# Attention-only lead-in, odd steps: the turning of phi placed behind the product with v, row scales ahead of phi's scaling, head 2's q and k asked for earlier

**Trace summary.** The page is one execution under the profiler, slowest core; times in us unless marked ns, Lnnn a source line. Parts: engine busy times, 40 slices in busy tenths (PEclk is TensorE's granted clock), DMA queues, the critical chain, the costliest instruction groups (busy, mean ns, idle before and its releaser), DMA issues.

```text
span 1148.8 us, 21924 instructions
## 1 busy us (share of the span) xinstructions
PE 1099.7 (96%) x6928; PEld 1020.3 (89%) x6928; DVE 580.5 (51%) x1313; ACT 560.8 (49%) x1259; POOL 496.9 (43%) x517
## 2 busy tenths in 40 slices
PE   4998999998999998999999999999999999999998
PEld 3677999998999998999999999899999999999996
DVE  5987656756756757756734333532323232232321
ACT  5777666675766676666753333222323232232322
POOL 5889557655756655656643444993000000000000
PEclk8999999999999999999999999899999999999999
DMA  7542432442343343343222233440000000000000
GB/s 177 138 116 51 124 99 72 115 107 61 92 114 89 99 109 87 90 117 90 57 65 74 83 82 83 125 124 28 27 0 27 0 27 0 0 27 0 27 0 27
DMA packets 100195, 81.36 MB, mean 71 GB/s; under 512 B 7729, under 2 KB 85553, under 8 KB 100145
## 3 DMA queue, kind: packets, MB, share of 16 engines
q1 hardware_dynamic: 100144, 80.77, 26.4%
HBM read 76.03 MB, written 4.72 MB: 70 GB/s over the span
## 4 chain that ended last, share of the span: by engine, by line
PE 81%; DVE 5%; issue 4%; DMA 3%; ACT 3%; POOL 1%; SPq 1%; DVEq 0%; ACTq 0%; POOLq 0%
PE ps L595 77%; DMA stage<-w_val 3%; PE ps L636 3%; PE ps L650 1%; DVE q_s L1125 1%; ACT pt_hi L913 1%; DVE Y L1348 1%; ACT prob L956 1%; SPq L355 1%; DVE prob L1209 1%; POOL prob L522 1%; DVE phi L1191 0%; DMA stage<-w_gate 0%; DVE znorm_e L1181 0%; DVE znorm L1179 0%
## 5 line engine op out<-in xcount | busy, mean ns | idle before, releaser
L595 PE MATMUL ps<-x_hi,WG 128*128 128x288 f32 x1536 | 326.2, 299 | 12.8 <-DVE Y L1348 11.7
L595 PEld LDWEIGHTS ps<-x_hi,WG 128*128 128x128 f32 x1536 | 252.4, 188 | 17.0 <-DVE pt_lo L1157 9.9
L595 PE MATMUL ps<-x_lo,WG 128*128 128x288 f32 x768 | 226.8, 295 | 0.0
L595 PE MATMUL ps<-c_hi,W 128*128 128x384 f32 x768 | 213.4, 340 | 2.9 <-DVE c_lo L1360 2.9
L509 POOL TENSOR_TENSOR WG<-stage,WG 128x512 fp32r<-128x512 f32 x96 | 129.1, 1363 | 125.1 <-ACT WG L941 125.1
L595 PE MATMUL ps<-W,g_hi 128*128 128x512 f32 x576 | 179.0, 391 | 0.0
L595 PE MATMUL ps<-h_hi,WO 128*128 128x288 f32 x768 | 166.2, 299 | 5.6 <-DVE Y L1348 5.6
L1365 DVE SCALAR_TENSOR_TENSOR g_raw<-g_raw,ps 128x384 f32<-128x384 f32 x96 | 53.2, 554 | 222.0 <-ACT g_raw L1101 222.0
L1101 ACT ACTIVATE g_raw<-ps 128x384 f32<-128x384 f32 x96 | 47.3, 492 | 212.3 <-PE ps L595 212.3
L595 PEld LDWEIGHTS ps<-c_hi,W 128*128 128x128 f32 x768 | 142.0, 190 | 8.0 <-DVE c_lo L1360 4.3
L522 POOL TENSOR_SCALAR prob<-prob,rscale 128x128 f32<-128x128 f32 (+4 forms) x160 | 109.1, 701 | 91.2 <-DVE rscale L1169 91.2
(11 more groups left out here) (104 smaller groups left out, 1829.6 us busy)
## 6 DMA issues: line engine op xcount, KB each, us to landing
stage<-w_out SPq DMA_DIRECT2D x64, 256.0 KB, 2.8
qk_st<-qk_t SPq DMA_DIRECT2D x54, 288.0 KB, 4.3
stage<-w_gate SPq DMA_DIRECT2D x48, 256.0 KB, 3.2
stage<-w_val SPq DMA_DIRECT2D x48, 256.0 KB, 3.0
out<-y_out SPq DMA_DIRECT2D x6, 768.0 KB, 3.5
qn_st<-q_n SPq DMA_DIRECT2D x16, 256.0 KB, 3.1
stage<-w_in SPq DMA_DIRECT2D x16, 256.0 KB, 2.7
v_st<-v_n SPq DMA_DIRECT2D x12, 256.0 KB, 2.7
```

Source lines behind the costliest of these rows:

```text
L595: return pe.matmul(o, l, r, start=start, stop=stop, skip_group_check=True)
```

**Timings so far.**

| What | us |
|---|---|
| median of 3 runs | 1146.13 (1146.13 to 1151.61) |
| the profiled execution's own time | 1150.61 |
| its span in the trace | 1148.8 |
| TensorE matmul busy over the span | 1099.7 (96%) |
| VectorE busy | 580.5 (51%) |
| ScalarE busy | 560.8 (49%) |
| GpSimd busy | 496.9 (43%) |

**Reference program.**

```python
scores = np.where(causal, -1000000000.0, scale * np.matmul(q, k.transpose(0, 1, 3, 2)))
a = np.exp(scores - scores.max(-1, keepdims=True))
a /= a.sum(-1, keepdims=True) + 1e-09
local = np.matmul(a, v)
q_p = np.where(q > 0, q, np.exp(q) - 1.0) + 1.0
mem_out = np.einsum('bhsd,bhde->bhse', q_p, M_prev) / (np.einsum('bhsd,bhd->bhs', q_p, z_prev)[..., None] + 1e-06)
g = 1.0 / (1.0 + np.exp(-beta))[None, :, None, None]
x = g * mem_out + (1 - g) * local            # heads side by side: (2304, 512)
x = (1.0 / (1.0 + np.exp(-(x @ w_gate))) * (x @ w_val)) @ w_out
h = x @ w_in
out = (h * np.clip(h + 3.0, 0.0, 6.0) / 6.0) @ w_out2
```

**Change tried.** In odd steps of the lead-in TensorE turns phi's first four tiles after the scores of tile 3 and the product with v, and no longer ahead of them; ScalarE and (in the last odd step) VectorE move them one place later. VectorE computes the row scales ahead of phi's scaling. In step (0, 1) the mask of tile 1 comes ahead of the phi scales. SyncE asks for head 2's q and k ahead of the first v, the memory matrix and the first three weight blocks; those weight blocks are asked for a step later, and every one of the six first blocks is split one step later.

```diff
         def first_block(n, p):
-            k = 2 * n + p - 1
+            k = 2 * n + p - 2
             return k if 0 <= k < GV else None
...
                 load_qk(u + 2)
+                if u == 0:
+                    for j in two:
+                        load_m_first(0, j)
+                    load_tiles(v_first[0], v_n, 0, ld_v_first[0])
+                if u == 1:
+                    for k in range(NST):
+                        stage_block(0, 0, k)
...
             load_phi(0)
-            stage_block(0, 0, 0)
-            load_tiles(v_first[0], v_n, 0, ld_v_first[0])
-            for j in two:
-                load_m_first(0, j)
-            for k in range(1, NST):
-                stage_block(0, 0, k)
             walk(sp, lead, step)
...  TensorE, lead, p == 1
                     v_tiles(0)
                     v_tiles(1)
-                    turn_phi(n, 0, None)
                     scores(n, p, 3)
                     v_tiles(2)
                     v_tiles(3, 4)
+                    turn_phi(n, 0, None)
                     turned_tile(0)
...  ScalarE, lead, p == 1, n < FIRST
                     cut_q(n + 1, 0)
-                    move_phi(n, 0)
                     exp_tile(n, p, 2)
                     if old:
                         x_high(n - 1, 1)
+                    move_phi(n, 0)
                     move_tile(n, 0, 0)
...  ScalarE, lead, p == 1, n == FIRST
-                    move_hi(n, p, "phi", 0, None)
                     exp_tile(n, p, 2)
                     x_high(n - 1, 1)
+                    move_hi(n, p, "phi", 0, None)
...  VectorE, lead, p == 0
                     mask_tile(n, 1, 0)
+                    if n == 0:
+                        mask_tile(n, 1, 1)
                     phi_scales(n)
...  VectorE, lead, p == 1, n < FIRST
-                    mask_tile(n, p, 1)
+                    if n >= 1:
+                        mask_tile(n, p, 1)
+                    row_scales(n, p)
                     phi_scaled(n)
-                    row_scales(n, p)
                     mask_tile(n, p, 2)
...  VectorE, lead, p == 1, n == FIRST
                     mask_tile(n, p, 1)
+                    row_scales(n, p)
                     phi_scaled(n)
-                    row_scales(n, p)
                     mask_tile(n, p, 2)
                     low_q(n + 1, 0)
                     mask_tile(n, p, 3)
+                    x_rest(n - 1, 1)
                     move_lo(n, p, "phi", 0, None)
-                    x_rest(n - 1, 1)
```

**Effect.** About level: a run takes 0.3% less time than it did.

Over 20 runs each, the changed kernel takes 1144.88 us (1142.40 to 1148.63) and the kernel before 1148.03 us (1145.09 to 1151.61): 3.15 us less, ratio 0.997 with a 95% interval of 0.996 to 0.998. In a later comparison the same two kernels stood at 1145.42 against 1147.41 us (10 and 19 runs, ratio 0.9982, 0.9968 to 0.9996). It is a real gain, of 0.2 to 0.4% by the first comparison and of 0.04 to 0.32% by the second.

What follows compares the result with a forecast made beforehand. TensorE, 96% busy, was taken as the limit over the whole span, with VectorE about as full in the lead-in. The terms 3.3 + 2.4 - 0.3 = 5.4 us gave 1140.7 us, range 1136.5 to 1145.5 us.

Steps and rivals of the forecast that it cites:

- the same three terms: Lead-in: step (0, 1) gains 3.3 us, steps 3, 5 and 7 together 2.4, the sixth weight block costs 0.3.
- The start: Step (0, 1): load first, weight block out, scaling some 3.5 us earlier; VectorE's own list lets about 3.3 us through.
- The odd steps: Steps 3, 5, 7: VectorE's idle time is won, not TensorE's whole 7.4 us phi wait; 0.8 us each.
- The gate that the step named: Step (2, 1): tile 4's scores start straight after VectorE's mask of tile 3, so TensorE meets that gate later; no size.
- The sixth weight block: Moves to step 7, where GpSimd also clears part of Y; charged as a 0.3 us loss.

**Why the prediction was partly wrong.**

The kernel became 3.15 us faster (1148.03 to 1144.88 us, ratio 0.997), and the main cause is that the first steps of the lead-in start earlier: GpSimd no longer waits 2.46 us for head 2's k in step 1, nor splits a weight block there (1.79 us), before it scales the rows. With the start alone changed (head 2's q and k loaded first, the weight blocks a step later) the kernel took 1144.38 us against 1147.62, ratio 0.9979 (0.9968 to 0.999). With the order of the odd steps alone changed it took 1145.70 us, ratio 0.999 (0.9979 to 1.0). In the traces the start gives about 2.2 us by step 2, the order makes each later pair of steps shorter (1.75 us together), and 0.8 us go back for a weight block that GpSimd now splits in a fuller step.

The forecast was 5.4 us, from the same three terms. The direction was right and all three sizes were too favourable. That the terms come to just 3.15 us, the measured gain, is luck. In the traces (two of the changed kernel, three of the kernel before) the changed kernel is 3.7 us ahead at step 9, but only 0.8 us at step 10, since TensorE's clock falls between the two. The spans differ by 2.3 us, so the other 1.5 us come behind step 10, where no code was changed and where the eleven traces differ by 7 us with the time at a reduced clock.

**The start, forecast at 3.3 us, was over-sized.** The step was: with head 2's q and k loaded first and no weight block in step 1, GpSimd can scale the rows 3.5 us earlier and VectorE's own list lets 3.3 us through. GpSimd did scale 3.3 us earlier (18.57 us for 21.87 in the first traces), but VectorE's list let only 2.4 us through: its mask of the last score tile (tile 4, 128x576) in step 1 went from 24.91 to 22.54 us. The gate was now the scaled phi, for which TensorE waited 2.44 us. In three traces of the kernel before, the tile-4 mask of step 2 starts at 32.91, 33.77 and 33.03 us (mean 33.24). In the six traces with the new start and GpSimd's old order in step 1, it starts at 30.89, 30.06, 30.14, 31.41, 32.56 and 31.10 us (mean 31.03; four of the six have the new order too): 2.2 us earlier. Two things took the rest. The earlier k lets GpSimd's split of it fall upon VectorE's small operations on the memory norm: an addition on 128x10 numbers took 1.15 us in the changed kernel, and 0.17 us once GpSimd was made to scale the rows first, which brought the first turned tile from 20.05 to 19.08 us. And TensorE left its lower clock at different times: its 12 transposes of step 1 took 1.41 us with the start alone changed and 2.20 us in the changed kernel, with the same work.

The Trainium skill, page "SBUF — State Buffer", section "Who interferes with whom", says that VectorE and GpSimd share a pair of ports, which the one that issues first holds for a whole instruction, and that a tensor_scalar of VectorE, in its 2-port modes, can contend for it while a tensor_reduce on trn2 never does. The traces agree: the addition is held until GpSimd's operation ends (15.90 plus 1.41 against 16.19 plus 1.15), and the reduce just ahead of it took 0.81 us beside GpSimd's split of k, and 0.81 us too in the run where GpSimd did not split k there.

**The odd steps, forecast at 0.8 us each for steps 3, 5 and 7, gave 0.63, 0.63 and 0.46 us.** The step was that not TensorE's wait for phi (7.4 us in five steps) but VectorE's idle time is what can be won, and nothing in step 9. With the order alone the pairs of steps fell from 17.50, 18.01 and 17.73 to 16.87, 17.38 and 17.27 us, and step 9 by 0.03. So the whole wait was indeed not to be had, and the term was 0.7 us too large (2.4 against 1.7). The gate that the step named was wrong, though. It took the scores of tile 4 to wait for VectorE's mask of tile 3. In step 5 of the changed kernel they start at 56.44 us, ahead of that mask (56.62): they wait for the mask of tile 2, as each tile's scores wait for the mask two tiles back, and what tile 3's mask holds up are the first scores of the next head, by 0.26 us. That wait and one of 0.32 us before the transposes are about what took the rest of the 1.19 us that TensorE had waited for phi in step 5. Over that pair TensorE is busy 16.7 us in both kernels, of 18.01 us before and of 17.38 in the changed one, and the chain of waits there, from 42 to 59 us, is TensorE's own work but for 0.67 us. Step 7 had least to give: phi's scaling was not held up by GpSimd there in the kernel before (0.81 us, and 1.62 in step 5), and TensorE had waited only 0.40 us for it.

**The sixth weight block, charged at 0.3 us, cost 0.8 us.** It was seen that it moves to step 7, but not what it would lie upon. With it, steps 7 and 8 took 18.50 us where they had taken 17.73 (old order), and 18.08 where they took 17.27 without it (new order). The forecast had GpSimd's clearing of Y in mind, but that stays in step 7 when the block is moved, and the two steps are then short. What the block lies upon is a VectorE operation. In the old order this is phi's scaling, 1.61 us for 0.81. In the new order the row scales come ahead of it, and it is their first operation: 0.98 us for an addition that takes 0.16 us alone. Putting the block into step 6 left steps 7 and 8 at 18.09 us, since GpSimd's split of k then lay on the same addition; two blocks in step 3 brought them to 17.28 us and made the pair with step 3 0.74 us longer. So the 0.8 us are the price of the block behind step 1, in each of the three places tried. Against its size this is the term that failed most.

**The starting level.** The forecast time, 1140.7 us, was worked out from a median of 1146.13 us over three runs; over 20 runs it was 1148.03. The forecast saving of 5.4 us from there would have been 1142.6 us. Of the 4.2 us between the forecast 1140.7 and the measured 1144.88, 1.9 are the starting level and 2.3 the saving.

What is shown: the price of the block and the gain of the order in the steps of the lead-in, and the addition held up in step 1, each by a run that changed that alone. Not shown is that the order adds to the kernel's time what it gives in the lead-in: with the start alone the kernel took 1144.38 us, no more than with both. What is only seen beside it: TensorE's clock fell near 98 us in both traces of the changed kernel and lengthened steps 9 to 10 from 20.54 to 23.54 and 23.26 us. That is nearly what the lead-in had won. The fall stood in five of six traces with the new order, in one of two with the start alone and in none of three of the kernel before, which met falls at other times. Whether the change brings it about stays open.

**What to carry to other kernels.**

When a load or an operation is made earlier, ask what the engine that receives it will then do, and beside which operation of its neighbour: here GpSimd's work moved on top of VectorE's smallest operations, and 0.16 us became 0.98 to 1.24. A wait of 7.4 us on one engine is worth only what the next gate leaves; measure the period of the step (0.63 us of 18.01) and not the wait. Work taken from a waiting stretch is not free later: here the moved block cost 0.7 to 0.8 us in each of three places. Before naming a gate, look up which instruction's wait it is: the scores that started 0.35 us behind a mask had not waited for it.

**What the runs showed of the hardware.**

- The length of a pair of steps, from step 2 to step 8, repeated within 0.05 us over two to six traces with the same code in it, with one exception of 0.26 us, while the times of single runs of one kernel spread over 6 us. These steps can be judged by such marks to 0.1 us where the time of the kernel resolves about 1 us.
- The record of the granted clock can be wrong at the start. The changed kernel's window says 1.00 (clock ahead of the DMA share):

```profile
20.00:24.00 4.00, 4.00 (x19) 3.33 (x17) 2.49 (x8) 2.61 (x9) 3.61 (x5) 1.00 0.59 157
```

  Yet its products of 128x288 start 0.24 us apart there (21.43, 21.67, 21.91), and 0.13 us apart near 56.7 us (56.66, 56.79, 56.92): it ran at half rate. The Trainium skill, page "TensorE: Matmul & The Clock Gate", section "Part 1: The HAM clock gate (the "warmup" mystery)", warns that the clock events of a trace have been seen to be unreliable; this case agrees.
- TensorE's clock fell near 98 us, at the entry to the dense stage, in six of eleven traces; it lengthened the 20.5 us from step 9 to step 10 by 1.5 to 3.0 us. In all six, TensorE had just been little at work: in windows of 2 us, it was busy 0.45 to 0.95 us in one at or just ahead of the fall (0.62 us from 94 to 96 us in the changed kernel, with 0.50 granted from 96 us on). But the five traces without the fall have such a window too (0.44 to 0.74 us), so why it falls in some and not in others stays open.
- An operation of VectorE on 5 or 10 numbers per partition took 0.16 to 0.17 us, and 0.98 to 1.24 us when it started while GpSimd was at work on a 128x512 or 128x576 tile; it then ended within 0.05 us of GpSimd's operation.
